# Top-k masks of three attention tiles made by a ScalarE ramp and a GpSimd subtraction

**Profile.** How to read it: one execution, slowest core, us unless ns; L and a number is a source line. 1 busy time by engine, 2 the same in 40 slices (tenths; PEclk the granted TensorE clock), 3 DMA queues, 4 the chain that set the end, 5 groups by cost and what they waited for, 6 DMA issues and landing times.

```text
span 1214.1 us, 19552 instructions
## 1 busy us (share of the span) xinstructions
PE 1182.4 (97%) x6644; PEld 1061.5 (87%) x6644; DVE 893.9 (74%) x1551; ACT 696.0 (57%) x1252; POOL 658.1 (54%) x402
## 2 busy tenths in 40 slices
PE   5888999999999999999999999999999999999998
PEld 5777989899999998999889999999999988998877
DVE  7999997988988951456756665656565648887876
ACT  7777766677777654442343333333333337887776
POOL 4867876565666668753497666666666630000000
PEclk8899999999999999999999999999999999999999
DMA  8034334243342332332232232222222122222230
GB/s 183 26 93 153 106 104 148 70 130 103 104 139 72 113 104 88 122 113 72 92 115 96 70 95 69 95 69 88 61 94 69 44 77 71 70 74 84 87 130 36
DMA packets 148391, 113.16 MB, mean 93 GB/s; under 512 B 30688, under 2 KB 122848, under 8 KB 148320
## 3 DMA queue, kind: packets, MB, share of 16 engines
q1 hardware_dynamic: 148320, 112.24, 29.8%
HBM read 105.14 MB, written 7.08 MB: 92 GB/s over the span
## 4 chain that ended last, share of the span: by engine, by line
PE 87%; DVE 11%; issue 2%; ACT 0%; POOL 0%; DMA 0%; DVEq 0%
PE ps L1106 17%; PE ps L935 15%; PE ps L948 15%; PE ps L1167 14%; PE ps L1292 8%; PE ps L1236 8%; DVE top L1771 5%; DVE work L1773 5%; PE ps L820 3%; PE ps L800 2%; PE ps L764 2%; PE ps L815 1%; PE ps L1048 0%; PE ps L1226 0%; PE ps L751 0%
## 5 line engine op out<-in xcount | busy, mean ns | idle before, releaser
L2203 POOL TENSOR_TENSOR w_lo<-w_raw,w_hi 128x1024 fp32r<-128x1024 f32 x90 | 219.2, 2435 | 130.5 <-ACT w_hi L1319 67.0
L1319 ACT ACTIVATE w_hi<-w_raw 128x1024 fp32r<-128x1024 f32 (+1 forms) x172 | 179.8, 1046 | 0.6 <-DMA w_raw<-in_k 0.6
L1771 DVE MAX8 top<-work 128x8 f32<-128x576 f32 x216 | 152.2, 746 | 0.0
L935 PE MATMUL ps<-x_hi,w_hi 128*128 128x384 f32 (+3 forms) x384 | 128.7, 335 | 1.2 <-POOL x_lo L2198 0.9
L935 PE MATMUL ps<-x_hi,w_lo 128*128 128x384 f32 (+3 forms) x384 | 127.4, 332 | 0.0
L935 PE MATMUL ps<-x_lo,w_hi 128*128 128x384 f32 (+3 forms) x384 | 127.2, 331 | 0.0
L1928 DVE SCALAR_TENSOR_TENSOR h_lo<-m_r,h_hi 128x384 fp32r<-128x384 f32 x96 | 115.7, 1207 | 1.2
L2246 POOL TENSOR_TENSOR w_lo<-w_raw,w_hi 128x1024 fp32r<-128x1024 f32 x24 | 58.0, 2417 | 108.0 <-ACT w_hi L1319 108.0
L1106 PE MATMUL ps<-w_hi,h_lo 128*128 128x512 f32 x296 | 116.2, 392 | 0.0
L1106 PE MATMUL ps<-w_lo,h_hi 128*128 128x512 f32 x296 | 116.0, 392 | 0.0
L1106 PE MATMUL ps<-w_hi,h_hi 128*128 128x512 f32 x296 | 115.4, 390 | 0.0
(11 more groups left out here) (212 smaller groups left out, 3279.3 us busy)
## 6 DMA issues: line engine op xcount, KB each, us to landing
w_raw<-in_moe_w SPq DMA_DIRECT2D x288, 256.0 KB, 2.9
w_raw<-in_moe_w_in SPq DMA_DIRECT2D x32, 256.0 KB, 2.7
w_raw<-in_moe_w_out SPq DMA_DIRECT2D x32, 256.0 KB, 3.0
spill<-y_out SPq DMA_DIRECT2D x5, 768.0 KB, 4.5
y_in<-spill SPq DMA_DIRECT2D x5, 768.0 KB, 4.4
vones<-in_v SPq DMA_DIRECT2D x8, 256.0 KB, 5.6
q_parts<-in_q SPq DMA_DIRECT2D x8, 256.0 KB, 4.1
out<-acc SPq DMA_DIRECT2D x8, 256.0 KB, 2.8
```

The lines of the kernel that those rows point to most:

```text
L935: last = nc.tensor.matmul(ps[:, bank, 0:w], wt[:, s, 0, c * P:(c + 1) * P], xt[:, c, token:token + w], start=(n == 0), stop=(n == len(term ...
L1319: return nc.scalar.activation(dst, src, ACT.Copy)
L1771: last = v_.max(top[:, b, op // 2, :], src)
L2203: g_.tensor_tensor(w_lo[:, s, :, :].rearrange("p a n -> p (a n)"), w_raw[:, s, :, :].rearrange("p a n -> p (a n)"), w_hi[:, s, :, :].rearr ...
```

**Old kernel.**

- median of three runs (lowest, highest): 1215.58 us (1215.13, 1216.13)
- the profiled execution, its own time: 1215.87 us
- its span: 1214.1 us
- busy: PE, DVE, ACT, POOL: 1182.4, 893.9, 696.0, 658.1 us
- chain that ended last: PE, DVE: 87%, 11%
- busy from 100 to 125 us: PE, DVE, ACT, POOL: 21.79, 24.93, 19.48, 21.24 us
- busy from 125 to 150 us: PE, DVE, ACT, POOL: 25.00, 24.97, 18.68, 21.26 us
- VectorE mask up to 185 us, shortest, median, longest of 12: 0.80, 0.95, 2.57 us
- GpSimd comparison, 19, mean; its product, 19, mean: 1.75 us; 1.42 us
- TensorE clock granted, 25 to 50 us; from 50 us on: 0.70; 1.00

**Reference program.**

```python
def _attn_ref(q, k, v):                      # 2 batches, 8 heads, 576 positions, 64 wide
    scores = scale * np.matmul(q, k.transpose(0, 1, 3, 2))
    kth = np.partition(scores, -top_k, axis=-1)[..., -top_k:-top_k + 1]     # top_k = 32
    mask = scores >= kth
    scores = np.where(mask, scores, -1000000000.0)
    scores = scores - np.max(scores, axis=-1, keepdims=True)
    attn = np.exp(scores)
    attn = attn / (np.sum(attn, axis=-1, keepdims=True) + 1e-09)
    return np.matmul(attn, v).astype(np.float32)
# x (1152 x 512) = attention output
#   _moe_ref:  8 experts, out += P[:, e] * (relu(x @ w1[e]) @ w2[e]), P from 8 row/column normalisations
#   _moe2_ref: h = x @ w_in; (h * tanh(softplus(h))) @ w_out
```

**Modification.** The masks of tiles 0, 1 and 2 (but for head 0 of tile 1) are made in two halves. ScalarE overwrites the scores with a ramp, relu(BIG * (threshold - score)), which is 0 for what is kept and huge for the rest; it does so for both heads of a pair, right behind the exponential of an odd step. GpSimd subtracts the ramp from the exponentials, one instruction for a head in place of two. The entries left out are then hugely negative, and the ScalarE copies of the transposed rows are relu in place of copy, which makes them zero. The even heads of tile 2 move from VectorE to this path.

```diff
--- before.py
+++ after.py
@@ -121,6 +121,7 @@
         vones = sb("vones", [P, B, KC, H, DV], where=early)
         late_q = sb("late_q", [P, 2, 2, P], F32R, where=early)
         negmax = sb("negmax", [P, 4], where=early)
+        big_t = sb("big_t", [P, 4], where=early)
         o_sb = sb("o_sb", [P, H, DV], where=early)
         rsum = sb("rsum", [P, H], where=early)
         rinv = sb("rinv", [P, H], where=early)
@@ -166,7 +167,7 @@
         id_zero, consts, v_ones, acc_zero = sem("id_zero"), sem("consts"), sem("v_ones"), sem("acc_zero")
         k_tr, k_copied, q_tr, q_copied = sem("k_tr"), sem("k_copied"), sem("q_tr"), sem("q_copied")
         s_ready, s_copied, topk = sem("s_ready"), sem("s_copied"), sem("topk")
-        chosen, pool_masked = sem("chosen"), sem("pool_masked")
+        threshold, below, pool_masked = sem("threshold"), sem("below"), sem("pool_masked")
         nm_ready, e_ready, p_tr, pt_copied = sem("nm_ready"), sem("e_ready"), sem("p_tr"), sem("pt_copied")
         pv_done, o_copied, r_sum, r_inv = sem("pv_done"), sem("o_copied"), sem("r_sum"), sem("r_inv")
         xn_done, x_tr, x_copied, x_split = sem("xn_done"), sem("x_tr"), sem("x_copied"), sem("x_split")
@@ -202,7 +203,8 @@
         OPS = 2 * ROUNDS
         MASKED = OPS - 1
 
-        POOL_ALL, POOL_TILES = MIX - 2, MIX - 1
+        POOL_ALL, POOL_TILES = MIX - 1, MIX - 1
+        BIG = 2.0 ** 80
 
         def pool_masks(T, h):
 
@@ -220,6 +222,10 @@
             else:
                 before = (T * NPAIR + h // 2) * 2 * OPS - pool_masks(POOL_TILES, 0)
             return before + 2 * op + h % 2 + 1 + TWO
+
+        def pool_pairs(T, h):
+
+            return T * NPAIR + h // 2
 
         def wait_masked(engine, T, h):
 
@@ -1406,11 +1412,25 @@
                 nc.scalar.activation(e_sb[:, h % 4, :], score_tile(T, h), ACT.Exp,
                                      bias=negmax[:, h % 4:h % 4 + 1], scale=SCALE).then_inc(e_ready, 1)
 
+            def masks_below(T, h):
+
+                heads = [k for k in (h, h + 1) if by_pool(T, k)]
+                if not heads:
+                    return
+                act.wait_ge(topk, topk_value(T, h + 1, OPS - 2))
+                at = h % 4
+                nc.scalar.mul(big_t[:, at:at + 2], top[:, at:at + 2, ROUNDS - 1, 7], BIG).then_inc(threshold, 1)
+                act.wait_ge(threshold, pool_pairs(T, h) + 1)
+                for k in heads:
+                    b = k % 4
+                    nc.scalar.activation(s_sb[:, b, :], s_sb[:, b, :], ACT.Relu, bias=big_t[:, b:b + 1],
+                                         scale=-BIG).then_inc(below, 1)
+
             def probs_copied(T, h):
                 act.wait_ge(p_tr, head(T, h) + 1 + E_BUFS)
-                last = copy(pT[:, h % 2, :, :].rearrange("p c n -> p (c n)"), ps[:, PT_BANK, :])
+                last = nc.scalar.activation(pT[:, h % 2, :, :].rearrange("p c n -> p (c n)"), ps[:, PT_BANK, :], ACT.Relu)
                 if h % 2 == 1:
-                    last = copy(p_rest[:, :], ps[:, O_BANK, 0:P])
+                    last = nc.scalar.activation(p_rest[:, :], ps[:, O_BANK, 0:P], ACT.Relu)
                 last.then_inc(pt_copied, 1)
 
             def output_copied(T, h, reused=True):
@@ -1488,6 +1508,10 @@
                         exponentials(T, h - 2)
                     elif before:
                         exponentials(T - 1, H + h - 2)
+                    if h > 1 and h % 2 == 1:
+                        masks_below(T, h - 3)
+                    elif h == 1 and before:
+                        masks_below(T - 1, H - 2)
                     if expert is not None and not new_x(expert, f):
                         hidden_a(expert, f)
                     if h in (0, 1) and not first and in_parts(T):
@@ -2279,12 +2303,9 @@
             def mask(T, h):
 
                 b = h % 4
-                pool.wait_ge(topk, topk_value(T, h, OPS - 2))
                 pool.wait_ge(e_ready, head(T, h) + 1)
-                g_.tensor_scalar(s_sb[:, b, :], s_sb[:, b, :], top[:, b, ROUNDS - 1, 7:8], None,
-                                 ALU.is_ge).then_inc(chosen, 1)
-                pool.wait_ge(chosen, pool_masks(T, h) + 1)
-                g_.tensor_tensor(e_sb[:, b, :], e_sb[:, b, :], s_sb[:, b, :], ALU.mult).then_inc(pool_masked, 1)
+                pool.wait_ge(below, pool_masks(T, h) + 1)
+                g_.tensor_tensor(e_sb[:, b, :], e_sb[:, b, :], s_sb[:, b, :], ALU.subtract).then_inc(pool_masked, 1)
 
 
             pair_low(1)
@@ -2317,21 +2338,25 @@
             for h in range(4, H):
                 mask(1, h)
             normalised(1, 0)
+            mask(2, 0)
             mask(2, 1)
             normalised(1, 1)
             queries_low(3)
             split_lo(0, 0)
             x_low(1)
             split_lo(1, 1)
+            mask(2, 2)
             mask(2, 3)
             chunk_a(*chunk_at(2, 5))
             chunk_a(*chunk_at(2, 6))
             hidden_low(*chunk_at(2, 7))
+            mask(2, 4)
             mask(2, 5)
             split_lo(4, 0)
             hidden_low(*chunk_at(3, 0))
             split_lo(5, 1)
             hidden_low(*chunk_at(3, 1))
+            mask(2, 6)
             mask(2, 7)
             split_lo(6, 2)
             chunk_a(*chunk_at(3, 2))
```

**Effect.** Slower: a run takes 1.1% more time than it did.

| | before | after |
|---|---|---|
| median (lowest, highest) | 1215.36 us (1215.07, 1216.13) | 1229.55 us (1228.65, 1229.88) |
| ratio, 95% interval | | 1.0109 (1.0097 to 1.0121) |
| span of the profiled execution | 1214.1 us | 1227.5 us |
| busy from 60 to 90 us: TensorE, VectorE | 26.02, 29.93 us | 21.85, 23.92 us |
| busy from 120 to 140 us: TensorE, VectorE | 19.84, 20.00 us | 16.43, 13.82 us |

A forecast was written before the change was run, and what follows sets the result against it. VectorE was taken to bound the changed tiles up to about 151 us, with TensorE right behind it in tile 2's later part; +2.7 - 0.7 + 0.5 = +2.5 us gave 1217.8 us, with 1212.5 to 1222 at 8 in 10.

The forecast's parts named there:

- VectorE's 5.7 us of masks: Tile 2: four masks leave VectorE, three of 1.28, 2.57 and 1.08 us and one at 0.80 us; most of the gain lost.
- TensorE starts its full stretch late: Tile 2, from 120.16 us: TensorE's weight loads show no wait until 153.01 us; this stretch was to start about 2.7 us late.
- the score copies of heads 6 and 7: Tile 2: score copies 6 and 7 come as late as TensorE, about 2.7 us, so VectorE, now early, waits for them.
- Its sum of +2.5 us: Whole kernel: +2.7 us TensorE delay, -0.7 us vanished waits, +0.5 us for ramps ahead of the hidden chunk's copies.
- the delay of TensorE, put at 2.7 us: Tile 2: x_hi, x_lo and TensorE come 3 us later; cheaper GpSimd work, two subtractions, gives 0.3 us back.
- a wait for the maximum until 112.0 us: Tile 2: the ramps wait for the pair's last maximum, expected perhaps 0.7 us sooner than before, at 112.0 us.
- ScalarE free at 113.7 us: Tile 2: after a 0.2 us scaling and two 0.7 us ramps, ScalarE is free at about 113.7 instead of 110.5 us.
- tiles 0 and 1 as carried by VectorE: Three changed tiles: the chain of waits runs on VectorE almost without a break, up to about 151 us.
- The small terms: At 153.01 us and behind, 0.7 us of waits vanish; ramps ahead of the hidden chunk's copies may cost 0.5 us.
- TensorE's wait of 0.72 us for `ha_lo`: At 153.01 us and behind: 0.7 us of the waits should vanish, counted as -0.7 us.
- the 0.5 us for hidden chunks: Ramps standing ahead of the hidden chunk's copies may cost 0.5 us, counted as +0.5 us.
- a wait and a duration: ScalarE in tile 2: waiting for the pair's last maximum until 112.0 us, then a 0.2 us scaling and two 0.7 us ramps.

**Why the prediction was wrong.**

**The main cause.** ScalarE works in program order, and the change puts a wait for VectorE's last maximum of a pair, and 1.7 us of ramps, ahead of the copies of x, the queries and the keys of the same step. In step 5 of tile 1, where ScalarE copies x of tile 0, that wait is 2.37 us; with the ramps it holds `x_hi` back by 4.05 us (it starts 5.69 us after the exponential, and 1.64 us before the change), and TensorE stands idle for 4.16 us. TensorE's granted clock is then 0.50 from about 74 to 84 us, and again from about 125 to 132 us. The score copies behind it come late, and VectorE, freed of four masks, idles 16.6 us. With the same instructions, but the ramps of step 5 behind the copies of x, the time went from 1229.55 to 1221.23 us. With the wait and like work added to the kernel before, its masks untouched, it took 1226.78 us: 11.3 us (9.2 to 13.4) beside the change's 13.3 us. By the starts of `x_hi` the 13.4 us between the two spans divide into 3.1 us that were there ahead of step 5 of tile 1, 4.05 us of the wait and the ramps in tile 1, and 6.3 us up to tile 2, of which about 5.0 us are the clock's.

The Trainium skill ("PSUM — Partial Sum Buffer", section "Engine vs sequencer instructions") calls the queues of ScalarE, VectorE and GpSimd strict FIFO. The trace agrees: for 2.37 us no instruction of ScalarE runs, though the copies of x behind the ramp have what they need (TensorE's transposes for them ended at 70.9 us, the copy ran at 75.66 us; in the kernel with those copies ahead of the ramps, they ran right behind the exponential).

**Right: the direction and the kind of mechanism.** The prediction said that most of VectorE's 5.7 us of masks would not come through, that the ramps stand between an exponential and the copy of x, that TensorE starts its full stretch late, and that the score copies of heads 6 and 7 then come late for VectorE. All of that is in the trace. It said 1217.8 us, with a range up to 1222 us; the time is 1229.55 us. Its sum of +2.5 us on the 1215.58 us before makes 1218.1 us, a slip of 0.3 us that changes nothing.

**The step that failed: the delay of TensorE, put at 2.7 us.** It was 11.0 us at `x_hi` of tile 1 and 13.4 us at `x_hi` of tile 2. The sum priced one step 5, that of tile 2, as if it began on time: a wait for the maximum until 112.0 us and ScalarE free at 113.7 us. In fact the exponential of that step ran at 119.16 us and not at 109.78 us. Nothing was waited for there, the ramps cost their 1.6 us, and `x_hi` was 11.0 us late, of which 7.1 us had come with it from tile 1. The same step stands in tile 1, with x of tile 0 and the first chunk of expert 0 behind it, and the sum had no term for it. It also took tiles 0 and 1 as carried by VectorE, with room for the ramps. The room was not there: of the 7.1 us at `x_hi` of tile 0, 3.07 us were there by the exponential ahead (70.44 against 67.37 us), of which VectorE's waits for scores in tile 0, 1.47 and 0.64 us, explain 2.1 us; the wait and the ramps are the other 4.05 us. The small terms did not matter: TensorE's wait of 0.72 us for `ha_lo` did vanish, as said, but new idle times of 1.90 and 1.74 us came ahead of it; the 0.5 us for hidden chunks was not measured apart.

**Missing: the clock.** The prediction has no term for TensorE's clock. The granted clock was 1.00 in both places before; after, it fell to 0.50, that is 1.2 instead of 2.4 GHz, at about 74 us, when TensorE had stood idle since 72.8 us, and was full again at about 84 us. With the idle time filled by transposes that nobody reads, and ScalarE's order and waits as they were, it stayed at 1.00, and the kernel took 1223.14 us: about 5.0 us of the loss, by how far the delay of x grew from tile 0 to tile 2 in either run.

The Trainium skill ("TensorE: Matmul & The Clock Gate", section "HAM oscillation — how this bites in real kernels") describes the like in a matmul loop that waits for its DMA: the wait puts the array back to the low clock, and the work behind it starts slow. The windows here agree, for a stop that another engine causes: the granted clock was 0.50 behind the stop of 4.16 us.

**Do the two costs compound?** The prediction added a wait and a duration. In the kernel before, the wait alone cost 6.0 us, the work alone 2.3 us, and both together 11.3 us. That is 3.0 us more than the sum, but the intervals of the three are wide enough to make the sum possible. Up to `x_hi` of tile 0 they only add (6.1 us late with both, 4.2 and 2.3 us apart), so adding them in ScalarE's step was no error. The excess arises later, behind a stop of TensorE that was 5.18 us with both and 3.62 us with the wait alone, with the granted clock at 0.50 for about 10 and 7 us. That the longer time at half clock makes the excess fits, but was not tested.

**The largest term that came out as nothing.** The 5.7 us of masks are off VectorE, but its busy time fell by only 3.0 us over the span, and the kernel with the old masks and ScalarE's burden was not slower than the changed one (1226.78 against 1229.55 us). What the masks would bring in a kernel whose ramps block nobody was not measured: the best order tried still left a loss of 4.7 us.

**Open.** What of the 4.7 us left after the move belongs to tile 0, where that order lost time of its own (VectorE idle 3.24 us, granted clock 0.50 from 36 to 56 us), and what to the ramps of steps 1 and 3, was not separated. Nor was what the new way through GpSimd's subtraction and the relu copies costs by itself; the run with wait and like work leaves 2.0 us for it, net of what the relief of VectorE gave back and within the noise.

**What to carry to other kernels.**

Work moved to an engine with free time cost little here by its duration (2.3 us for 17.0 us of added ScalarE work) and more by what it waits for (6.0 us for the wait alone), since everything behind it in that engine's order waits too: look for the first copy behind the new wait that a full engine needs, in every tile and not only in the one where the gain is expected. The place has two sides: too early blocks other work (1229.55 us), too late starves the consumer that the same engine serves next (1252.17 us); with only the ramps of step 5 moved behind the copies of x it was 1221.23 us, still above the 1215.4 us before. When TensorE gets a new idle time (4.16 and 2.76 us here), read the granted clock behind it and price the slow stretch as well.

**What the runs showed of the hardware that was not expected.**

- A stop of TensorE of 4.16 us was followed by about 8 us of work at half clock (granted clock 0.50), and one of 2.76 us by about 7 us. By the estimate from the run with the idle time filled, the two places cost about 3.1 and 1.9 us, on top of the stops.
- Filling with transposes kept the clock up: 32 of them in 3.67 us, and 30 more in tile 2, with a granted clock of 1.00 in both stretches (70 to 86 us and 120 to 134 us). The Trainium skill ("TensorE: Matmul & The Clock Gate", section "Part 4: PE-mode transpose") says that the full clock does not engage for TensorE's transpose mode. Here it stayed; the profile lists these transposes as MATMUL and does not show whether they ran in that mode, so the statement is neither confirmed nor refuted for it.
- A wait with no added work is not free: 6.0 us for ScalarE's wait alone, with its own busy time unchanged (696.1 against 696.0 us).
